# Output products of a gated layer issued for two steps of d_ff at a time, with four places in the ring of gated steps

## The diff under test

The output products of steps 0 and 1 are issued in step 3, those of 2 and 3 in step 5, and so on: an odd step from the third on issues two, an even step none. For each of the three banks the three products of the first of the two steps are followed by the three of the second. The last two steps of a tile are issued singly behind it, as before. The ring has four places, and the sigmoid waits for the output of the pair that held its place. To make room, the buffer of the first k of one head pair now shares its memory with buffers that come into use later.

```diff
-    H_SLOTS = 3
+    H_SLOTS = 4
...
-                        act.wait_ge(out_summed, TC * (n - H_SLOTS) + TC)
+                        act.wait_ge(out_summed, TC * ((n - H_SLOTS) // 2 * 2) + 2 * TC)
...
-            def output(u, f):
+            def output(u, steps):
-                n, s = FC * u + f, f % H_SLOTS
-                pe.wait_ge(h_lo_set, n + 1)
+                pe.wait_ge(h_lo_set, FC * u + steps[-1] + 1)
                 if u == 0:
-                    pe.wait_ge(wo_lo_set, f // 2 + 1)
+                    pe.wait_ge(wo_lo_set, steps[-1] // 2 + 1)
                 for g in range(TC):
-                    if f == 0:
-                        if u:
+                    tokens, ps = slice(P * g, P * (g + 1)), acc_ps[g][:, :]
+                    for f in steps:
+                        if f == 0 and u:
                             pe.wait_ge(row_copied, TC * (u - 1) + g + 1)
-                    tokens, ps = slice(P * g, P * (g + 1)), acc_ps[g][:, :]
-                    pe.matmul(ps, h_hi[:, s, tokens], wo_hi[:, f, :], start=f == 0, stop=False)
-                    pe.matmul(ps, h_hi[:, s, tokens], wo_lo[:, f, :], start=False, stop=False)
-                    pe.matmul(ps, h_lo[:, s, tokens], wo_hi[:, f, :], start=False, stop=f == FC - 1).then_inc(out_summed, 1)
+                        s = f % H_SLOTS
+                        pe.matmul(ps, h_hi[:, s, tokens], wo_hi[:, f, :], start=f == 0, stop=False)
+                        pe.matmul(ps, h_hi[:, s, tokens], wo_lo[:, f, :], start=False, stop=False)
+                        pe.matmul(ps, h_lo[:, s, tokens], wo_hi[:, f, :], start=False, stop=f == FC - 1).then_inc(out_summed, 1)
...
-                    if f >= LAG:
-                        output(u, f - LAG)
+                    if f > LAG and f % 2:
+                        output(u, (f - LAG - 1, f - LAG))
...
-                        output(u, FC - LAG + c // 2)
+                        output(u, (FC - LAG + c // 2,))
```

More of the change, by code:

```diff
@@ L128, in linear_attention_moe_moe @@
             v2_buf = sb("v2_buf", [G, 2, J, DH + 1], F32, first_v)
+            k1_buf = sb("k1_buf", [G, 2, J, DH], F32, first_v)
         with ExitStack() as act_in:
@@ L142, in linear_attention_moe_moe @@
         row_T = sb("row_T", [P, 2, KC, P])
-        pad = sb("pad_w", [P, 4 * 2 * J * DH + 2 * J * (DH + 1) - KC * E - 2 * KC * P])
-        with ExitStack() as first_k:
-            k1_buf = sb("k1_buf", [G, 2, J, DH], F32, first_k)
         row_buf = sb("row_buf", [P, TC, D])
+        pad = sb("pad_w", [P, 4 * 2 * J * DH + 2 * J * (DH + 1) - KC * E - 2 * KC * P - TC * D])
         kv_bd = sb("kv_bd", [P, 2, PAIRS, P])
```

## The computation

```python
# attention: q softmaxed over the head's 64, k over the 576 positions
kv = np.einsum('bhsd,bhse->bhde', k_s, v)
attn = np.einsum('bhsd,bhde->bhse', q_s, kv)
x = attn.transpose(0, 2, 1, 3).reshape(B * S, H * D)      # 2304 x 512

# first layer (d_ff = 1536)
gate = 1.0 / (1.0 + np.exp(-(x @ w_gate)))
val = x @ w_val
x = gate * val @ w_out

# second layer: each token goes to the one of 8 experts with the largest logit
probs = softmax(x @ w_route)
y = relu(x[slots] @ w1[e]) @ w2[e]                        # d_ff = 1024, capacity 576
out[i] = probs[i, e] * y[slot of i]
```

## Baseline

| | before |
|---|---|
| time, median of 3 runs | 796.38 us (792.74 to 797.59) |
| profiled execution's own time | 792.73 us |
| its span | 791.1 us |
| TensorE busy | 750.6 us (95%) |
| VectorE busy | 271.9 us (34%) |
| ScalarE busy | 295.0 us (37%) |
| GpSimd busy | 234.9 us (30%) |
| products of the gate and value, 128x384 | 6 groups of 288, 335 to 347 ns each |
| products of the output, 128x512 | 3 groups of 216: 419, 397 and 397 ns each |

### Profiler output for the unedited kernel

How to read it: one execution, slowest core, us unless ns; L and a number is a source line. 1 busy time by engine, 2 the same in 40 slices (tenths; PEclk the granted TensorE clock), 3 DMA queues, 4 the chain that set the end, 5 groups by cost and what they waited for, 6 DMA issues and landing times.

```text
span 791.1 us, 11595 instructions
## 1 busy us (share of the span) xinstructions
PE 750.6 (95%) x4508; PEld 679.8 (86%) x4508; DVE 271.9 (34%) x591; ACT 295.0 (37%) x509; POOL 234.9 (30%) x216
## 2 busy tenths in 40 slices
PE   1899999999999999999999999999899999999996
PEld 1689798999899889989899989998788898997985
DVE  8754521120234423353311111322333451443532
ACT  2666543121344444344423113323422442433432
POOL 4577631131123421243111311233011552242202
PEclk9999999999999999999999999999999999999999
DMA  9982298500111121121000002141103624351331
GB/s 214 262 265 52 47 25 205 152 1 1 40 31 46 46 57 43 46 47 31 16 25 1 1 1 94 54 126 41 41 1 107 208 72 155 126 152 67 113 119 46
DMA packets 88373, 62.88 MB, mean 79 GB/s; under 512 B 47876, under 2 KB 78088, under 8 KB 88328
## 3 DMA queue, kind: packets, MB, share of 16 engines
q1 hardware_dynamic: 83976, 52.77, 26.8%
q0 software_dynamic: 4352, 9.49, 3.8%
HBM read 47.24 MB, written 15.00 MB: 79 GB/s over the span
## 4 chain that ended last, share of the span: by engine, by line
PE 87%; DVE 5%; ACT 2%; DMA 2%; issue 2%; POOL 1%; POOLq 0%; SPq 0%; DVEq 0%; ACTq 0%
PE val_ps L1062 9%; PE val_ps L1064 8%; PE gate_ps L1062 8%; PE val_ps L1063 8%; PE gate_ps L1064 8%; PE gate_ps L1063 8%; PE acc_ps L1133 7%; PE acc_ps L1135 6%; PE acc_ps L1134 6%; PE acc_ps L1263 3%; PE acc_ps L1262 3%; PE acc_ps L1264 3%; PE rank_ps L1156 2%; PE attn_ps L1109 1%; DVE k_part L820 1%
## 5 line engine op out<-in xcount | busy, mean ns | idle before, releaser
L547 POOL TENSOR_TENSOR h_lo<-h_act,h_hi 128x384 fp32r<-128x384 f32 x72 | 72.9, 1012 | 316.6 <-ACT h_hi L706 316.6
L939 DVE TENSOR_TENSOR h_act<-val_ps,h_act 128x384 f32<-128x384 f32 x72 | 40.1, 557 | 274.6 <-PE val_ps L1064 274.6
L706 ACT ACTIVATE h_hi<-h_act 128x384 fp32r<-128x384 f32 x72 | 37.8, 525 | 239.0 <-DVE h_act L939 239.0
L1062 PE MATMUL gate_ps<-x_hi,wg_hi 128*128 128x384 f32 x288 | 99.8, 347 | 0.0
L1062 PE MATMUL val_ps<-x_hi,wv_hi 128*128 128x384 f32 x288 | 98.8, 343 | 0.0
L1064 PE MATMUL val_ps<-x_hi,wv_lo 128*128 128x384 f32 x288 | 96.9, 336 | 0.0
L1064 PE MATMUL gate_ps<-x_hi,wg_lo 128*128 128x384 f32 x288 | 96.7, 336 | 0.0
L1063 PE MATMUL val_ps<-x_lo,wv_hi 128*128 128x384 f32 x288 | 96.6, 335 | 0.0
L1063 PE MATMUL gate_ps<-x_lo,wg_hi 128*128 128x384 f32 x288 | 96.5, 335 | 0.0
L1133 PE MATMUL acc_ps<-wo_hi,h_hi 128*128 128x512 f32 x216 | 90.4, 419 | 0.0
L1134 PE MATMUL acc_ps<-wo_lo,h_hi 128*128 128x512 f32 x216 | 85.7, 397 | 0.0
(11 more groups left out here) (185 smaller groups left out, 1445.8 us busy)
## 6 DMA issues: line engine op xcount, KB each, us to landing
w_raw<-in_moe_w SPq DMA_DIRECT2D x36, 512.0 KB, 6.1
k_buf<-in_k SPq DMA_DIRECT2D x16, 288.0 KB, 3.2
q_buf<-in_q SPq DMA_DIRECT2D x32, 144.0 KB, 4.0
v_buf<-in_v SPq DMA_DIRECT2D x32, 144.0 KB, 3.5
moe_rows<-row_buf SPq DMA_DIRECT2D x18, 256.0 KB, 2.0
out_rows<-zeros SPq DMA_DIRECT2D x1, 4608.0 KB, 23.2
wg_raw<-in_moe_w_gate SPq DMA_DIRECT2D x6, 512.0 KB, 7.8
wv_raw<-in_moe_w_val SPq DMA_DIRECT2D x6, 512.0 KB, 7.4
```

The source lines that it names most:

```text
L547: pool.tensor_tensor(h_lo[:, s, :], h_act[:, s, :], h_hi[:, s, :].bitcast(F32), ALU.subtract).then_inc(h_lo_set, 1)
L706: act.activation(h_hi[:, s, :], h_act[:, s, :], ACT.Copy).then_inc(h_hi_set, 1)
L939: dve.tensor_tensor(h_act[:, s, :], val_ps[:, 0:T], h_act[:, s, :], ALU.mult).then_inc(gated, 1)
L1062: pe.matmul(ps, whi, xhi, start=n == 0, stop=False)
```

## Measured

The edit cost 0.86% of the run time.

The changed kernel takes 802.19 us (median of 5 runs, 801.32 to 803.72) beside 796.36 us for the kernel before (5 runs, 792.74 to 797.59). The ratio is 1.0086, interval 1.0058 to 1.0114: slower by 0.6 to 1.1%. The median of the kernel before rests on a wide spread, which goes in part with TensorE's mean granted clock: of 13 further executions the three at 796 us or more had a clock of 0.991 or 0.992, and the four fastest, 792.1 to 792.4 us, 0.993 to 0.996; the median of the 13 is 792.71. The profiled executions are one at 792.73 us (span 791.1, clock 0.996) and one of the changed kernel at 801.71 us (span 800.1, clock 0.992).

What follows compares the result with a forecast made beforehand. The prediction took TensorE, busy 95% of the span, to bound the first layer. Waits of 6.3 and 1.0 us less 0.6 saved gave 6.7 us on 796.4; it forecast 803 us, range 796 to 808.

Steps and rivals of the forecast that it cites:

- Six products per bank save nothing: Output products: six per bank in place of three save nothing, as starts lie 0.23 us apart within and across banks.
- this rival: Output banks: opening one costs time (419 ns against 397); 108 fewer openings give back 2.4 us, ending at 794 us.
- Fewer returns from the output to the value product: Between output and value product: each return avoided saves a few hundredths of a microsecond, about 0.6 us in all.
- The lost cover of exp(k): Step 8, tiles 0, 2, 3: without the output, the third pair's kv product waits for exp(k), 3 times 2.1, 6.3 us.
- The lost cover of the k maximum in step 4: Step 4: the transpose of the second pair's k maximum waits about 0.3 us for VectorE's reduce, three times, 1 us.

## Looking back

### Why the prediction was right in its time, and which of its sizes were off

**The main cause.** In the three tiles with attention the output of step 8 had filled TensorE's time while ScalarE computed exp(k) for the third head pair. Issued in the odd steps only, it no longer does: TensorE waits 2.13 us in front of the kv product, three times, 6.4 us in all, and behind two of the waits it runs at half clock for some 3 us, which costs another 1.5 us each. With only the output of step 8 moved behind its value product, in the kernel before, the time rose to 801.6 us, a ratio of 1.0105 (1.0078 to 1.0133), and tiles 2 and 3 took 95.64 and 95.60 us against 95.68 and 95.70 with the whole change and 92.00 and 91.97 before.

**Six products per bank save nothing: right.** Products of the output start 0.23 us apart within a bank and across banks. With the two steps issued together but three products per bank, a tile without attention takes 82.15 us, as with six. The profile's 419 ns for the first product of a bank, against 397, suggested a cost of opening one, and the prediction named 794 us as the time if it were real; but the median of that group is 394 ns, and the mean is drawn up by 37 of its 216 records, which last 470 to 776 ns. In the changed kernel two such records (0.69 us at 206.52 and 209.91) stand first in the two single outputs at the end of a tile, among the products of x. The 108 openings that this rival saved were also too many: with the last two steps of each tile issued singly it is 90 of 216, which at its own price would be 2.0 us and not 2.4.

**Fewer returns from the output to the value product, 0.6 us saved: too much.** A tile without attention shrinks from 82.19 to 82.15 us, which over six tiles is 0.24 us.

**The lost cover of exp(k), 6.3 us: right.** 6.4 us were measured. The reasoning was that ScalarE's chain takes as long whatever TensorE does, so the 2.1 us taken from in front of the kv product become idle time; from VectorE's multiply to the kv product it is indeed 4.11 us in both traces.

**The lost cover of the k maximum in step 4, 1.0 us: next to nothing.** The prediction had the transpose of the second head pair's k maximum wait 0.3 us in each of the three tiles, since VectorE's reduce takes 1.57 us and TensorE would come 1.25 us behind VectorE's multiply; but these distances had been read in step 8. In step 4 of tile 2 of the changed kernel the multiply ends at 239.72, the reduce at 241.19 and the gate product only at about 241.25, 1.5 us behind the multiply; transposes of q in front of the gate product had held TensorE up by 0.2 us.

```profile
241.08 0.34 PE L1063 MATMUL gate_ps<-x_hi,wg_lo 128*128 128x384 f32 x1
241.34 0.28 PE L1079 MATMUL misc_ps<-ident,k_part 96*128 96x96 f32 x1
```

The transpose (L1079) starts 0.26 us behind the start of the product in front of it, where gate products follow each other at 0.17 us, so it waits less than 0.1 us; in tiles 0 and 3 the distance is 0.23 and 0.25 us.

**What the sum left out: the clock.** Nothing was put down for the clock, and the wait costs more than its length. With the wait of the changed kernel filled by ten useless products the clock stayed full, and tiles 2 and 3 were 1.53 and 1.56 us shorter than with the change, some 3 us together. In tile 0 the clock did not fall behind the same wait in the changed kernel's trace, though it did when the output of step 8 alone was moved in the kernel before.

**Why the time still fitted.** The forecast was 6.7 us on 796.4, and 802.2 was measured. Between the two profiled executions the rise is 9.0 us (791.1 to 800.1); against the median of 792.7 that the kernel before showed over 13 further executions it is 9.5. The sum had nothing for the 3 us of clock, and had its two small terms at 0.4 us (1.0 of wait less 0.6 saved) where next to no wait and 0.24 us of saving came, 0.6 us too much; this left it some 2.5 us short. The median that it was added to was about 3.7 us high, so the errors nearly cancelled. The direction and the place were right; the exactness of the time was partly luck.

**How deep the lost cover went.** Moving the kv product alone behind the value product took away its waits and left 801.6 us: q's first transpose then waited 6.7 us in all for GpSimd's normalised q, where it had waited 1.7. Moving the transposes of q one place later too brought 794.2 us, a ratio of 1.0009 (0.9990 to 1.0028) to the kernel before, and bared a third end of the chain, the sigmoid of step 8, with 3.5 us of wait in the three tiles. So the pairing itself costs nothing and gains next to nothing, 0.04 us in a tile without attention; its price is the cover that it takes from one step.

### What to carry to other kernels

Where an engine is busy 95% of the time, its order of work is also the hiding place of the chains on the other engines: before work is moved from one step to another, look for the products in front of which it stood, and compare when their inputs land with when the engine will now come. A start 0.1 us behind the end of another engine's work, as the kv product had before the change, is a wait of nearly zero that grows by the whole length of what is taken away. When one such wait is cured, look again at the next use of the same chain, since several of its ends may have lost the same cover, as three had here.

### What the runs showed of the hardware

An idle stretch of 2.13 us in front of small products (24 of 65 columns) was enough to bring TensorE to half clock in two of three tiles of the changed kernel, for about 3 us each time, and not in the third; with only the kv product moved behind the value product it fell behind a wait of 1.39 us in tile 2 and stayed full behind one of 1.38 us in tile 3. Whether it falls cannot be told from the length of the wait alone.

The loads of function tables around the exponentials are long beside the work. From the timeline of ScalarE in the kernel before, tile 2:

```profile
266.50 1.28 ACT L633 ACT_TABLE_LOAD   x1
267.80 0.85 ACT L633 ACTIVATE q_buf<-q_buf 96x768 f32<-96x768 f32 x1
268.55 0.83 ACT L636 ACTIVATE k_buf<-k_buf 96x768 f32<-96x768 f32 x1
269.39 1.28 ACT L703 ACT_TABLE_LOAD   x1
270.69 0.49 ACT L703 ACTIVATE h_act<-gate_ps 128x384 f32<-128x384 f32 x1
```

Two loads of 1.28 us stand against 1.68 us of exponentials, one in front of exp(q), which comes ahead of exp(k), and one in front of the sigmoid. The Trainium skill, "ScalarE: Activation LUTs", section "What ACT_TABLE_LOAD costs", gives about 1283 ns for the load and about 1380 ns more of draining for every switch to a different set. The trace agrees with the load. No such draining is seen: the second load starts 0.01 us behind the end of exp(k), and the sigmoid 0.02 us behind the load, so here the measurement decides, and a switch costs 1.3 us.
